# Linear attention and two MLPs on one core: state decays from the copied last column, gated low halves on GpSimd, another order of VectorE at mixing

## The chip, the core and the metric

The kernel runs on one core of a Trainium2 chip. Its engines are TensorE (PE in the profile), VectorE (DVE), ScalarE (ACT), GpSimd (POOL) and SyncE (SP), which here only starts DMAs. Each has its own queue of instructions; between them stand waits on semaphores. The metric is the time of one execution on the device in microseconds (us).

## What is computed

Three layers, one behind the other, for 4 batches of 768 tokens and 384 features (8 heads of 48):

```python
f = 1.0 / (1.0 + np.exp(-f_logit))
for t in range(S):
    state = f[:, :, t, :, None] * state + np.einsum('bhd,bhe->bhde', k[:, :, t], v[:, :, t])
    y[:, :, t] = np.einsum('bhd,bhde->bhe', q[:, :, t], state)
...
h = xt @ U @ V                      # mixes tokens; xt is x with features first
u = x + h.transpose(0, 2, 1)
x2 = u + np.maximum(u @ w_ch1, 0.0) @ w_ch2
...
```

The third layer is a gated MLP (`w_in`, a GELU, a norm, `w_sg` over tokens, `w_out`). The change doesn't touch it.

## The kernel before

The attention takes each batch in six chunks of 128 tokens, 24 chunks in all, each for all four pairs of heads at once. For a chunk the forget gates become a running product along the tokens. `scan` makes it as 1/decay (`growth`, four instructions); `grow_k` multiplies k by it (semaphore `kd_done`); `decay_q` makes the decay itself out of `growth` in `fkq` (`decay_done`) and multiplies q by it (`qd_done`). TensorE makes `scores` of k and q in PSUM, `mask` multiplies them on VectorE by a triangle into SBUF, and `output_of` (lines 786 and 808) makes the outputs and the chunk's sum of k and v (`y_done`). `update_state` adds the old state to that sum and multiplies by the decay at the chunk's last column. Before, that factor is a tile `fade`, made by GpSimd as last column x `minus_blocks`, a mask of -1 in the two diagonal blocks of a pair of heads and 0 elsewhere. Outside these blocks the sums in PSUM hold the zeros that were put there at the start.

Every fp32 product of the MLPs is made of three: each operand is split in a high half (rounded to fp32r) and a low half (the rest), and `matmul_split` (lines 47 to 49) multiplies high x high, high x low and low x high. ScalarE makes high halves, VectorE the low halves of what is computed (`mix`, `uT_l`, `hid_l`, `x_l`), GpSimd the low halves of the weights U, V, w1 (4 groups of 3 pieces) and w2 (12 pieces), counted by `w_lo`.

The order is written out by hand on each engine. `alone` attends to the first batch's six chunks with nothing beside it but fillers on TensorE. Then a phase (a, b, c) attends to chunk c of batch a and works at the first MLP of batch b = a - 1; its matmul tiles ("hid" 0 to 11 of one half, then "x2") are shared out by `BEFORE` and `BEHIND`, so many tiles before and behind the chunk's output. Each tile of 384 columns goes to one of four PSUM banks and needs the bank of the tile four places earlier to be emptied. With c = 0 a phase begins with the mixing: `mix_x` (U), the halves of `mix`, `spread_mixed` (V, six tiles, lines 692 and 694), six additions to `xT` (`uT_added`), their halves, and then the first hidden tiles. Chunk 6 is that of the first mixing; chunk 7 stands beside hidden tiles 7 to 11.

Two waits set the work around the change: TensorE's `spread_mixed` waits for the low half of `mix`, which VectorE makes behind everything that `phase` puts ahead of it; and SyncE loads the next chunk into one of three places only when the earlier one is free.

## Time and profile before

| | |
|---|---|
| median of 3 timed runs | 722.68 us (721.9 to 723.0) |
| profiled execution | 721.16 us |
| its span on the core | 718.4 us |
| TensorE busy | 696.8 us, 97% |
| VectorE busy | 410.3 us, 57% |
| ScalarE busy | 238.8 us, 33% |
| GpSimd busy | 121.9 us, 17% |

The span is shorter than the execution's time by what lies around it. Busy shares are means over stages: the lone attention lasts until about 55 us, the phases with attention until about 360 us, the last batch's first MLP until about 425 us, and the third layer fills the rest. Matmuls overlap in the records, so a busy TensorE may still work slowly: one matmul with 384 columns is shown as 0.33 us at full clock, and such matmuls then start some 0.17 us apart.

### The profile page before, as it was taken

The page shows a single profiled execution, that of the slowest core. Times are in us where ns is not written, and L with a number is a line of the kernel's source. Part 1 is how long each engine was busy: PE and PEld are TensorE (multiplying, and loading weights), DVE is VectorE, ACT ScalarE, POOL GpSimd, SP SyncE. Part 2 cuts the span into 40 slices and gives each one's busy share as a digit, 9 for nine tenths or more (in the row PEclk, how much of TensorE's full clock was granted, in tenths as well). Part 3 has the DMA queues.
Part 4 walks back from the last instruction along what each step waited for, and adds up shares of the span by engine and source line. Part 5 has one row for each costly group of instructions (what it writes and reads, how often), then busy time and mean ns, then how long its engine had stood idle before and what let it go on. Part 6 is the DMA issues. An engine that isn't in the chain of part 4 may idle for free. (4 is left out here: it accounts for less than half of the span.)

```text
span 718.4 us, 13214 instructions
## 1 busy us (share of the span) xinstructions
PE 696.8 (97%) x5537; PEld 667.5 (93%) x5537; DVE 410.3 (57%) x726; ACT 238.8 (33%) x432; POOL 121.9 (17%) x138
## 2 busy tenths in 40 slices
PE   8986999999999999999999999899999999999997
PEld 8976889999999999999999999899989999998996
DVE  6998755646745656656625322286563656556244
ACT  4564722423422424423403313064124104313310
POOL 2224831000011000011100302134022103203000
PEclk9999999999999999999999999999999999999999
DMA  7893111211211212110002200160030021001001
GB/s 207 252 288 90 54 56 54 88 54 54 87 55 54 88 54 87 54 55 28 35 2 78 82 29 34 51 246 1 20 113 1 1 75 58 1 23 45 2 0 67
DMA packets 28300, 48.84 MB, mean 68 GB/s; under 512 B 3024, under 2 KB 14288, under 8 KB 28240
## 3 DMA queue, kind: packets, MB, share of 16 engines
q1 hardware_dynamic: 25040, 43.27, 19.6%
q10 hardware_dynamic: 3200, 4.72, 1.9%
q8 instruction: 44, 0.72, 0.4%
q14 instruction: 16, 0.13, 0.1%
HBM read 38.54 MB, written 9.44 MB: 67 GB/s over the span
## 5 line engine op out<-in xcount | busy, mean ns | idle before, releaser
L47 PE MATMUL ps_m<-uT_h,w_h 128*128 128x384 f32 x288 | 98.5, 342 | 2.1 <-DVE hid_l L522 2.1
L47 PE MATMUL ps_m<-hid_h,w_h 128*128 128x384 f32 x288 | 98.4, 342 | 0.0
L49 PE MATMUL ps_m<-uT_h,w_l 128*128 128x384 f32 x288 | 96.9, 337 | 0.0
L48 PE MATMUL ps_m<-uT_l,w_h 128*128 128x384 f32 x288 | 96.8, 336 | 0.0
L49 PE MATMUL ps_m<-hid_h,w_l 128*128 128x384 f32 x288 | 96.4, 335 | 0.0
L48 PE MATMUL ps_m<-hid_l,w_h 128*128 128x384 f32 x288 | 96.2, 334 | 0.0
L522 DVE SCALAR_TENSOR_TENSOR hid_l<-ps_m,hid_h 128x384 fp32r<-128x384 f32 x96 | 52.1, 555 | 65.4 <-ACT hid_h L41 65.4
L41 ACT ACTIVATE hid_h<-ps_m 128x384 fp32r<-128x384 f32 x96 | 46.9, 490 | 106.6 <-PE ps_m L49 106.2
L292 POOL TENSOR_TENSOR fade<-minus_blocks,fkq 112x384 f32<-112x384 f32 x20 | 26.8, 1340 | 232.1 <-DVE fkq L561 232.1
L47 PE MATMUL psum<-w_sgT_h,vn_h 128*128 128x384 f32 x192 | 64.1, 334 | 0.0
L48 PE MATMUL psum<-w_sgT_l,vn_h 128*128 128x384 f32 x192 | 64.1, 334 | 0.0
L49 PE MATMUL psum<-w_sgT_h,vn_l 128*128 128x384 f32 x192 | 64.1, 334 | 0.0
L1246 DVE SCALAR_TENSOR_TENSOR spatial<-psum,gain,bias 128x384 f32<-128x384 f32 x32 | 19.7, 616 | 68.8 <-PE psum L49 64.4
L47 PEld LDWEIGHTS ps_m<-uT_h,w_h 128*128 128x128 f32 x288 | 54.5, 189 | 3.4 <-DVE hid_l L522 2.4
L47 PEld LDWEIGHTS ps_m<-hid_h,w_h 128*128 128x128 f32 x288 | 54.1, 188 | 1.8 <-issue 0.6
L48 PEld LDWEIGHTS ps_m<-uT_l,w_h 128*128 128x128 f32 x288 | 54.5, 189 | 0.0
L49 PEld LDWEIGHTS ps_m<-uT_h,w_l 128*128 128x128 f32 x288 | 54.5, 189 | 0.0
L48 PEld LDWEIGHTS ps_m<-hid_l,w_h 128*128 128x128 f32 x288 | 54.1, 188 | 0.0
L49 PEld LDWEIGHTS ps_m<-hid_h,w_l 128*128 128x128 f32 x288 | 54.0, 188 | 0.0
L516 DVE TENSOR_TENSOR stage<-ps_m,uT_h 128x384 f32<-128x384 f32 x24 | 13.3, 554 | 71.2 <-PE ps_m L49 71.2
L41 ACT ACTIVATE gated_h<-gated 128x384 fp32r<-128x384 f32 x32 | 16.8, 525 | 82.7 <-DVE gated L1254 82.7
L546 DVE TENSOR_TENSOR_SCAN growth<-fkq,cap 112x128 f32<-112x128 f32 x96 | 40.4, 482 | 3.0 <-ACT fkq L347 3.0
(156 smaller groups left out, 1466.5 us busy)
## 6 DMA issues: line engine op xcount, KB each, us to landing
fkq<-fkq_dram SPq DMA_DIRECT2D x72, 224.0 KB, 2.8
v<-v_rows_dram SPq DMA_DIRECT2D x24, 256.0 KB, 3.6
w_raw<-moe_w_ch_dram SPq DMA_DIRECT2D x8, 576.0 KB, 6.3
x_dram<-stage ACTq DMA_DIRECT2D x8, 576.0 KB, 3.0
out_dram<-o_sb SPq DMA_DIRECT2D x24, 192.0 KB, 1.9
x_a<-x_dram SPq DMA_DIRECT2D x2, 1152.0 KB, 5.6
w_sgT_raw<-moe_w_sgT_dram SPq DMA_DIRECT2D x6, 384.0 KB, 5.2
x_b<-x_dram SPq DMA_DIRECT2D x2, 1152.0 KB, 8.1
```

The lines of the kernel that those rows point to most:

```text
L41: return nc.scalar.activation(out, src, func)
L47: nc.tensor.matmul(out, lh, rh, start=start, stop=False)
L48: nc.tensor.matmul(out, lh, rl, start=False, stop=False)
L49: return nc.tensor.matmul(out, ll, rh, start=False, stop=stop)
L292: nc.gpsimd.tensor_tensor(fade[:, n % 2, :, :], spread(minus_blocks[:, :], 1, HP), last.to_broadcast([ROWS, HP, 2 * D]), ALU.mult).then_in ...
L516: nc.vector.tensor_tensor(x2, src, hi, ALU.add).then_inc(x2_added, 1)
L522: nc.vector.scalar_tensor_tensor(out=hid[1][:, i, :], in0=src, scalar=0.0, in1=hid[0][:, i, :].bitcast(F32), op0=ALU.max, op1=ALU.subtract ...
L546: nc.vector.tensor_tensor_scan(growth[:, hp, :], fkq[:, n % RING, 0, hp, :], cap[:, :], 1.0, ALU.mult, ALU.min).then_inc(scan_done, 1)
L1246: nc.vector.scalar_tensor_tensor(out=spatial[:, i % 2, :], in0=src[:, 0:NT], scalar=gain[:, tile:tile + 1], in1=bias[:, cols], op0=ALU.mul ...
```

## The change

1. The decay of the state. GpSimd's `fade` and VectorE's `minus_blocks` go. GpSimd's other instruction for the same chunk, a copy of the decay's last column into `ends` (112x4, so far for the largest decay at the end), stays, and VectorE multiplies by `ends` itself, read 96 times over.
2. GpSimd's low halves. U's waits for `kd_done` 5, V's is cut in two that wait for `kd_done` 6 and 7 (so each starts when `grow_k` ends and `mask` begins), w1's first group waits for `qd_done` 7 (two pieces) and for the first tile of the spreading (the third piece), its second and third groups for the fifth addition. TensorE waits in the first hidden tiles for each piece of the first group as it comes to it.
3. VectorE's order. At the mixing `grow_k` moves behind the low half of `mix`; in other chunks it moves behind the first, and `mask` behind the second of the tiles "before".
4. ScalarE's order. The high half of w1's second group moves from chunk 5 to the first mixing, ahead of `mix`; with c = 0 `exp(n + 2)` moves behind the halves of u^T.

```diff
             def load_f(n):
                 if n >= RING:
                     sp.wait_ge(qd_done, n - RING + 1)
-                    sp.wait_ge(fade_done, states_after(n - RING))
                     sp.wait_ge(ends_done, n - RING + 1)
...
-            def fade_of(n):
+            def ends_of(n):
                 pool.wait_ge(decay_done, n + 1)
-                last = fkq[:, n % RING, 0, :, P - 1:P]
-                if n % NC < NC - 1:
-                    unless_first(pool, state_done, states_after(n - 2) if n >= 2 else 0)
...
-                    nc.gpsimd.tensor_tensor(fade[:, n % 2, :, :], spread(minus_blocks[:, :], 1, HP),
-                                            last.to_broadcast([ROWS, HP, 2 * D]), ALU.mult).then_inc(fade_done, 1)
                 nc.gpsimd.tensor_copy(ends[:, n, :], fkq[:, n % RING, 0, :, P - 1]).then_inc(ends_done, 1)
...
             for n in range(CHUNKS):
-                fade_of(n)
+                ends_of(n)
                 if n == 3:
+                    pool.wait_ge(kd_done, 5)
                     lo_of_U()
                 if n == 4:
-                    lo_of_V()
+                    pool.wait_ge(kd_done, 6)
+                    lo_of_V(0)
+                if n == 5:
+                    pool.wait_ge(kd_done, 7)
+                    lo_of_V(1)
                 if n == NC:
-                    lo_of_w1(0)
-                    pool.wait_ge(filled, G_MIX + 1)
-                    lo_of_w1(1)
-                    lo_of_w1(2)
+                    pool.wait_ge(qd_done, 7)
+                    lo_of_w1(0, (0, 1))
+                    pool.wait_ge(filled, G_UT + 1)
+                    lo_of_w1(0, (2,))
+                    pool.wait_ge(uT_added, 5)
+                    lo_of_w1(1, range(CT))
+                    lo_of_w1(2, range(CT))
...
-                if attending and n + 2 < CHUNKS:
-                    exp(n + 2)
                 if c == 0:
+                    if a == 1:
+                        hi_of_w1(1)
                     evacuate(b, MIX)
...
+                if attending and n + 2 < CHUNKS:
+                    exp(n + 2)
...
-                nc.vector.memset(minus_blocks[:, :], 0.0).then_inc(blocks_zero, 1)
-                dve.wait_ge(blocks_zero, 1)
-                nc.vector.memset(minus_blocks[0:D, 0:D], -1.0).then_inc(blocks_zero, 1)
-                nc.vector.memset(minus_blocks[64:ROWS, D:2 * D], -1.0).then_inc(blocks_zero, 1)
...
-                dve.wait_ge(fade_done, states_after(n))
+                dve.wait_ge(ends_done, n + 1)
...
-                nc.vector.tensor_tensor(old, new, fade[:, n % 2, :, :], ALU.mult).then_inc(state_done, 1)
+                last = ends[:, n, :].rearrange("p (j o) -> p j o", o=1).to_broadcast([ROWS, HP, 2 * D])
+                nc.vector.scalar_tensor_tensor(out=old, in0=new, scalar=-1.0, in1=last,
+                                               op0=ALU.mult, op1=ALU.mult).then_inc(state_done, 1)
...
                 if goes_on:
                     scan(n + 1)
-                    grow_k(n + 1)
                 if c == 0:
                     evacuate(b, MIX)
+                    if goes_on:
+                        grow_k(n + 1)
                     mixed_parts(b)
-                if attending:
-                    mask(n)
-                if c == 0:
+                    if attending:
+                        mask(n)
                     for item in UTS[3:6]:
                         evacuate(b, item)
-                for item in before:
+                for i, item in enumerate(before):
                     evacuate(b, item)
+                    if c and goes_on and i == 0:
+                        grow_k(n + 1)
+                    if c and attending and i == 1:
+                        mask(n)
...
-                        if b == 0 and c == 0:
-                            pe.wait_ge(w_lo, w1_lo(i // 3))
+                        if b == 0:
+                            pe.wait_ge(w_lo, w1_lo(0) - CT + 1 + c)
```

Three places in the order that this gives. First VectorE at the first mixing, before (growth is the scan of chunk 7, fkq<-fkq,growth is `grow_k`, L532 and L528 are low halves, L538 and L534 the additions):

```order
68 L590 TENSOR_TENSOR x_l<-ps_m,x_h 128x384 [waits x_hi]
69 L546 SCALAR_TENSOR_TENSOR growth<-fkq,cap 112x128 [waits decay_done,gate_done]
70 L546 SCALAR_TENSOR_TENSOR growth<-fkq,cap 112x128 x3
71 L553 TENSOR_TENSOR fkq<-fkq,growth 112x512 [waits k_in1,scan_done]
72 L532 TENSOR_TENSOR mix<-ps_m,mix 64x384 [waits hi_done]
73 L538 TENSOR_TENSOR xT<-ps_m,xT 128x384 [waits filled] x3
74 L532 TENSOR_TENSOR uT_l<-xT,uT_h 128x384 [waits hi_done]
75 L538 TENSOR_TENSOR xT<-ps_m,xT 128x384 [waits filled]
76 L532 TENSOR_TENSOR uT_l<-xT,uT_h 128x384 [waits hi_done] x2
77 L538 TENSOR_TENSOR xT<-ps_m,xT 128x384 [waits filled] x2
```

and now:

```order
65 L588 TENSOR_TENSOR x_l<-ps_m,x_h 128x384 [waits x_hi]
66 L542 SCALAR_TENSOR_TENSOR growth<-fkq,cap 112x128 [waits decay_done,gate_done]
67 L542 SCALAR_TENSOR_TENSOR growth<-fkq,cap 112x128 x3
68 L528 TENSOR_TENSOR mix<-ps_m,mix 64x384 [waits hi_done]
69 L549 TENSOR_TENSOR fkq<-fkq,growth 112x512 [waits k_in1,scan_done]
70 L534 TENSOR_TENSOR xT<-ps_m,xT 128x384 [waits filled] x3
71 L528 TENSOR_TENSOR uT_l<-xT,uT_h 128x384 [waits hi_done]
72 L534 TENSOR_TENSOR xT<-ps_m,xT 128x384 [waits filled]
73 L528 TENSOR_TENSOR uT_l<-xT,uT_h 128x384 [waits hi_done] x2
74 L534 TENSOR_TENSOR xT<-ps_m,xT 128x384 [waits filled] x2
```

`grow_k` has changed places with the low half of `mix`; the rest stands as it did.

Next GpSimd from the low half of V to the third group of w1, before:

```order
22 L303 TENSOR_TENSOR V_l<-V_raw_l,V_h 128x768 [waits w_hi]
23 L294 COPY ends<-fkq 112x4 [waits decay_done]
24 L292 TENSOR_TENSOR fade<-minus_blocks,fkq 112x384 [waits state_done,decay_done]
25 L294 COPY ends<-fkq 112x4
26 L310 TENSOR_TENSOR w_l<-w_raw,w_h 128x384 [waits w_hi]
27 L310 TENSOR_TENSOR w_l<-w_raw,w_h 128x384 x2
28 L310 TENSOR_TENSOR w_l<-w_raw,w_h 128x384 [waits w_hi,filled]
29 L310 TENSOR_TENSOR w_l<-w_raw,w_h 128x384 x2
30 L310 TENSOR_TENSOR w_l<-w_raw,w_h 128x384 [waits w_hi]
31 L310 TENSOR_TENSOR w_l<-w_raw,w_h 128x384 x2
```

and now:

```order
14 L294 TENSOR_TENSOR V_l<-V_raw_l,V_h 128x384 [waits w_hi,kd_done]
15 L284 COPY ends<-fkq 112x4 [waits decay_done]
16 L294 TENSOR_TENSOR V_l<-V_raw_l,V_h 128x384 [waits w_hi,kd_done]
17 L284 COPY ends<-fkq 112x4 [waits decay_done]
18 L301 TENSOR_TENSOR w_l<-w_raw,w_h 128x384 [waits w_hi,qd_done]
19 L301 TENSOR_TENSOR w_l<-w_raw,w_h 128x384
20 L301 TENSOR_TENSOR w_l<-w_raw,w_h 128x384 [waits w_hi,filled]
21 L301 TENSOR_TENSOR w_l<-w_raw,w_h 128x384 [waits w_hi,uT_added]
22 L301 TENSOR_TENSOR w_l<-w_raw,w_h 128x384 x2
23 L301 TENSOR_TENSOR w_l<-w_raw,w_h 128x384 [waits w_hi]
24 L301 TENSOR_TENSOR w_l<-w_raw,w_h 128x384 x2
```

V stands in two parts around a copy of `ends`, the fade is gone, and the nine pieces of w1 wait for VectorE's and TensorE's progress (`qd_done`, `filled`, `uT_added`) at three points.

Last VectorE in chunk 7, before (scores<-ps_sc is the mask, hid_l the low halves of the hidden tiles):

```order
87 L590 TENSOR_TENSOR x_l<-ps_yu,x_h 128x384 [waits x_hi]
88 L546 SCALAR_TENSOR_TENSOR growth<-fkq,cap 112x128 [waits decay_done,gate_done]
89 L546 SCALAR_TENSOR_TENSOR growth<-fkq,cap 112x128 x3
90 L553 TENSOR_TENSOR fkq<-fkq,growth 112x512 [waits k_in2,scan_done]
91 L573 TENSOR_TENSOR scores<-ps_sc,causal 128x1024 [waits const_ready,y_done,scores_done]
92 L522 SCALAR_TENSOR_TENSOR hid_l<-ps_m,hid_h 128x384 [waits hi_done] x5
```

and now:

```order
84 L588 TENSOR_TENSOR x_l<-ps_yu,x_h 128x384 [waits x_hi]
85 L542 SCALAR_TENSOR_TENSOR growth<-fkq,cap 112x128 [waits decay_done,gate_done]
86 L542 SCALAR_TENSOR_TENSOR growth<-fkq,cap 112x128 x3
87 L518 SCALAR_TENSOR_TENSOR hid_l<-ps_m,hid_h 128x384 [waits hi_done]
88 L549 TENSOR_TENSOR fkq<-fkq,growth 112x512 [waits k_in2,scan_done]
89 L518 SCALAR_TENSOR_TENSOR hid_l<-ps_m,hid_h 128x384 [waits hi_done]
90 L569 TENSOR_TENSOR scores<-ps_sc,causal 128x1024 [waits const_ready,y_done,scores_done]
91 L518 SCALAR_TENSOR_TENSOR hid_l<-ps_m,hid_h 128x384 [waits hi_done] x3
```

The low half of hidden tile 7 follows the scans at once; `grow_k` stands one, and the mask two tiles further back.

## Rows read from the trace of the kernel before

**Rows 1.** The page, part 1: busy us (share of the span) xinstructions of each engine

```profile
PE 696.8 (97%) x5537; PEld 667.5 (93%) x5537; DVE 410.3 (57%) x726; ACT 238.8 (33%) x432; POOL 121.9 (17%) x138
```

**Rows 2.** Waits: engine, tile and line, for whom: us in total, times, longest us

```profile
PE ps_m L692 <- DVE mix L532: 6.8, 4, 4.9
...
PE ps_m L739 <- DVE cap L502: 2.1, 1, 2.1
...
PE ps_yu L786 <- issue: 1.6, 1, 1.6
```

**Rows 3.** Timeline of DVE, attention alone: start us, us, instructions, idle before and releaser

```profile
24.66 0.56 DVE L586 TENSOR_TENSOR state<-state,fade 112x384 f32<-112x384 f32 x1
...
31.81 1.27 DVE L586 TENSOR_TENSOR state<-state,fade 112x384 f32<-112x384 f32 x1
...
39.67 2.08 DVE L586 TENSOR_TENSOR state<-state,fade 112x384 f32<-112x384 f32 x1
```

**Rows 4.** Timeline of POOL, 30 to 95 us

```profile
31.66 1.00 POOL L299 TENSOR_TENSOR U<-U_raw,U 128x384 fp32r<-128x384 f32 x1
...
39.52 1.81 POOL L303 TENSOR_TENSOR V_l<-V_raw_l,V_h 128x768 fp32r<-128x768 f32 x1
...
55.34 5.93 POOL L310 TENSOR_TENSOR w_l<-w_raw,w_h 128x384 fp32r<-128x384 f32 x6
...
81.34 12.59 POOL L316 TENSOR_TENSOR w_l<-w_raw,w_h 128x384 fp32r<-128x384 f32 x12
```

**Rows 5.** Timeline of PE, the first mixing

```profile
63.56 0.68 PE L692 MATMUL ps_m<-V_h,mix 128*128 128x384 f32 x1 [4.88 <-DVE mix L532]
...
67.63 0.42 PE L47 MATMUL ps_m<-uT_h,w_h 128*128 128x384 f32 x1
```

**Rows 6.** Timeline of ACT, around the first mixing

```profile
53.28 1.15 ACT L41 ACTIVATE w_h<-w_raw 128x1152 fp32r<-128x1152 f32 x1
...
57.97 0.63 ACT L342 ACTIVATE fkq<-fkq 112x512 f32<-112x512 f32 x1 [1.95 <-DMA fkq<-fkq_dram]
```

**Rows 7.** Timeline of DVE, the first mixing

```profile
56.53 5.65 DVE L546 TENSOR_TENSOR_SCAN growth<-fkq,cap 112x128 f32<-112x128 f32 x4
...
62.94 0.56 DVE L532 TENSOR_TENSOR mix<-ps_m,mix 64x384 fp32r<-64x384 f32 x1
```

**Rows 8.** Windows: us, PE busy (x), granted clock, DMA share, GB/s

```profile
55.00:70.00 15.00, 10.12 (x61) 0.89 0.32 81
```

**Rows 9.** Timelines of PE (three lines) and DVE, chunk 7

```profile
82.23 0.44 PE L47 MATMUL ps_m<-uT_h,w_h 128*128 128x384 f32 x1
...
90.88 0.69 PE L47 MATMUL ps_m<-uT_h,w_h 128*128 128x384 f32 x1 [2.11 <-DVE hid_l L522]
...
94.06 0.53 PE L786 MATMUL ps_yu<-fkq,state 112*32 112x128 f32 x8
...
83.87 3.99 DVE L546 TENSOR_TENSOR_SCAN growth<-fkq,cap 112x128 f32<-112x128 f32 x4
87.89 1.33 DVE L553 TENSOR_TENSOR fkq<-fkq,growth 112x512 f32<-112x512 f32 x1
89.15 1.21 DVE L573 TENSOR_TENSOR scores<-ps_sc,causal 128x1024 f32<-128x1024 f32 x1
```

**Rows 10.** Timelines of PE (two lines) and DVE, mixing of the second batch

```profile
174.13 0.41 PE L692 MATMUL ps_m<-V_h,mix 128*128 128x384 f32 x1 [0.87 <-DVE mix L532]
...
176.76 0.45 PE L47 MATMUL ps_m<-uT_h,w_h 128*128 128x384 f32 x1
...
171.31 1.36 DVE L546 TENSOR_TENSOR_SCAN growth<-fkq,cap 112x128 f32<-112x128 f32 x4
172.70 0.69 DVE L553 TENSOR_TENSOR fkq<-fkq,growth 112x512 f32<-112x512 f32 x1
173.42 0.56 DVE L532 TENSOR_TENSOR mix<-ps_m,mix 64x384 fp32r<-64x384 f32 x1
```

**Rows 11.** The page, part 5: the group of hid_l, busy us, mean ns of one

```profile
L522 DVE SCALAR_TENSOR_TENSOR hid_l<-ps_m,hid_h 128x384 fp32r<-128x384 f32 x96 | 52.1, 555 | 65.4 <-ACT hid_h L41 65.4
```

More of the change, by code:

```diff
@@ L83, in attention_and_first_mlp @@
         state = sb("state", [ROWS, HP, 2 * D])
-        fade = sb("fade", [ROWS, 2, HP, 2 * D])
-        minus_blocks = sb("minus_blocks", [ROWS, 2 * D])
         ends = sb("ends", [ROWS, CHUNKS, HP])
@@ L96, in attention_and_first_mlp @@
         f_in, k_in, qv_in = [[sem(f"{n}_in{i}") for i in range(RING)] for n in ("f", "k", "qv")]
-        consts_zero, const_ready, blocks_zero = sem("consts_zero"), sem("const_ready"), sem("blocks_zero")
+        consts_zero, const_ready = sem("consts_zero"), sem("const_ready")
         exp_done, gate_done, scan_done = sem("exp_done"), sem("gate_done"), sem("scan_done")
@@ L101, in attention_and_first_mlp @@
         kd_done, qd_done = sem("kd_done"), sem("qd_done")
-        fade_done, ends_done = sem("fade_done"), sem("ends_done")
+        ends_done = sem("ends_done")
         scores_done, kd_turned = sem("scores_done"), sem("kd_turned")
@@ L199, in w2_piece @@
             return w[:, 3 * i:3 * i + 3, :]
-        U_LO, V_LO = 1, 2
+        U_LO, V_LO = 1, 3
         def w1_lo(i):
@@ L283, in constants @@
                     .then_inc(const_ready, 1)
-            def fade_of(n):
+            def ends_of(n):
                 pool.wait_ge(decay_done, n + 1)
-                last = fkq[:, n % RING, 0, :, P - 1:P]
-                if n % NC < NC - 1:
-                    unless_first(pool, state_done, states_after(n - 2) if n >= 2 else 0)
-                    if n == 0:
-                        pool.wait_ge(blocks_zero, 3)
-                    nc.gpsimd.tensor_tensor(fade[:, n % 2, :, :], spread(minus_blocks[:, :], 1, HP),
-                                            last.to_broadcast([ROWS, HP, 2 * D]), ALU.mult).then_inc(fade_done, 1)
                 nc.gpsimd.tensor_copy(ends[:, n, :], fkq[:, n % RING, 0, :, P - 1]).then_inc(ends_done, 1)
@@ L299, in lo_of_U, with lo_of_V, lo_of_w1 @@
                 nc.gpsimd.tensor_tensor(lo, U_raw_parts[:, :, :, 1, :], hi.bitcast(F32), ALU.subtract).then_inc(w_lo, 1)
-            def lo_of_V():
+            def lo_of_V(half):
                 pool.wait_ge(w_hi, 2)
-                nc.gpsimd.tensor_tensor(Vs[1][:, :], V_raws[1][:, :], Vs[0][:, :].bitcast(F32),
+                cols = slice(half * NT, (half + 1) * NT)
+                nc.gpsimd.tensor_tensor(Vs[1][:, cols], V_raws[1][:, cols], Vs[0][:, cols].bitcast(F32),
                                         ALU.subtract).then_inc(w_lo, 1)
-            def lo_of_w1(i):
+            def lo_of_w1(i, parts):
                 pool.wait_ge(w_hi, 3 + i)
-                for c in range(CT):
+                for c in parts:
                     raw, hi, lo = [w1_piece(w, i)[:, c, :] for w in (w1_raw, w1_h, w1_l)]
@@ L319, in _ @@
             for n in range(CHUNKS):
-                fade_of(n)
+                ends_of(n)
                 if n == 3:
+                    pool.wait_ge(kd_done, 5)
                     lo_of_U()
                 if n == 4:
-                    lo_of_V()
-                if n == NC:
-                    lo_of_w1(0)
-                    pool.wait_ge(filled, G_MIX + 1)
-                    lo_of_w1(1)
-                    lo_of_w1(2)
+                    pool.wait_ge(kd_done, 6)
[3 more added lines that the diff above has]
+                    lo_of_V(1)
+                if n == NC:
+                    pool.wait_ge(qd_done, 7)
[5 more added lines that the diff above has]
+                    lo_of_w1(2, range(CT))
                 if n == NC + 1:
-                    lo_of_w1(3)
+                    lo_of_w1(3, range(CT))
                     for i in range(4):
@@ L427, in alone @@
                         hi_of_w1(0)
-                    if n == 5:
-                        hi_of_w1(1)
                 keep_xT(NC - 1)
@@ L462, in phase @@
                             rows_of_kd(n)
+                if attending and n + 2 < CHUNKS:
+                    exp(n + 2)
+                if c == 0:
                     if b:
```

## The prediction

> **What bounds the kernel now.** I read the page first: TensorE is busy for 97% of the span [rows 1]. The change leaves all of TensorE's matmuls as they are, so only its idle time and its slow stretches can be won. Next, TensorE's waits, where the reader is to see how little there is: 6.8 us in four waits for VectorE's low half of the mixed rows (one of them 4.9 us), 2.1 us at the start, 1.6 us ahead of one attention output [rows 2], and 2.11 us at 90.88 for a bank that VectorE empties [rows 9]. Apart from the later waits for mix, 1.9 us in three, all lie in the first 100 us. Then I read VectorE and GpSimd side by side around them.
>
> In the stage that attends alone, VectorE's product of state and fade takes 0.56 us as a rule, but 1.27 us at 31.81 and 2.08 us at 39.67 [rows 3]. GpSimd's low half of U runs from 31.66 for 1.00 us, that of V from 39.52 for 1.81 us [rows 4]: both products end 0.4 us behind the end of GpSimd's instruction. At the first mixing the four scans for chunk 7 take 5.65 us [rows 7] instead of 1.36 us [rows 10], while GpSimd makes six low halves of w1 of 0.99 us each from 55.34 to 61.27 [rows 4]. That is 1.41 us a scan: one GpSimd piece and one scan of 0.34 us in turn. Behind the scans stand grow_k and then the low half of mix (62.94), for which TensorE sits idle for 4.88 us until 63.56 [rows 5, 7]. The same comes at 83.87: scans 3.99 us, grow_k 1.33 instead of 0.69 us, within GpSimd's run of twelve pieces of w2 from 81.34 to 93.93 [rows 4, 9, 10]. But the mask, which reads PSUM, takes 1.21 us in the middle of that run [rows 9], no longer than its 1024 columns need. So VectorE's instructions with two inputs in SBUF stop for GpSimd, and those with one in PSUM do not. Over the 15 us that hold the longest wait the mean granted clock is 0.89 of full speed [rows 8]: for a few us TensorE is at the lower of its two levels, 1.2 of 2.4 GHz.
>
> **The sum, part by part.** Times in the trace of before stay as coordinates.
>
> Fades. Twenty GpSimd products go, none on the path by itself. VectorE's product keeps its place and becomes a three-operand one with ends read repeatedly. I cost it at nothing: hid_l, of that form, size and with a PSUM input, takes 555 ns [rows 11], the plain product 0.56 us [rows 3]. How the repeated input reads is in no row, so the bounds are wide on the slow side: nothing, and the 0.13 us by which the form is longer at 512 columns a row (0.69 us for grow_k, [rows 10]) in each of four states of the lone stage, 0.5 us. The wait for ends_done is for a copy made one chunk earlier, so it costs nothing. Three memsets fewer before the constant on which TensorE's first instruction waits [rows 2]: between 0 and 0.5 us, I take 0.2 us, since GpSimd's selects end nearly as late.
>
> U and V. Their low halves now start when grow_k has ended, beside the mask, which is in PSUM and 1.2 us long; U is 1.00 us and each half of V 0.9 us, so both fit. The two products return to 0.56 us: 0.71 + 1.52 = **2.2 us** [rows 3]. It is on the path: in this stage each chunk goes from the state product through scan, grow_k, mask and output back to the state, and TensorE's fillers no longer cover it (1.6 us of idle ahead of one output [rows 2]). Bounds 1.7 to 2.3 with that.
>
> First mixing. Two pieces of w1, 0.99 us each, start behind q's decay of chunk 6. Before, that decay and a fade (none of which is left) stood ahead of 55.34 [rows 4], so I put the start at about 54.6 and the end at 56.6, when the scans start (56.53); at 55.34 they would cost the scans less than 1 us, and the high half of mix is not there before 58.1. The scans then take 1.4 us, the low half of mix stands ahead of grow_k, and ScalarE no longer takes exp(8), which waits for its DMA until 57.97, ahead of the high half of mix. Its own new task there, the high half of a w1 piece, is 1.15 us [rows 6]; from the end of x_h at some 56.0 it fits ahead of the end of the mixing product, some 57.6. So this mixing should look like the later ones: there TensorE starts 0.71 us after the start of VectorE's low half and comes to its first hidden product 2.63 us later [rows 10]. TensorE's scores end at 58.68 (63.56 less 4.88 [rows 5]); with 0.2 us of wait the spreading starts at 58.86 and the hidden products at 61.49, against 67.63 [rows 5]: **6.1 us**, of which 1.4 us is the low clock (4.07 against 2.63 us). Bounds 5.0 to 6.2. grow_k, 0.69 us [rows 10], fits between the low half of mix and the first addition, which waits for TensorE's start and its first pair.
>
> A new wait there. The second piece group of w1 now waits for the fifth addition: the first starts at about 59.5, and five additions and three low halves at some 0.48 us each end at 63.3. It needs 3 x 0.99 us, 66.3; hidden tile 3 is due on TensorE at 61.49 + 27 x 0.18 = 66.3 (36 matmuls take from 82.23 to 88.77, 0.18 us each [rows 9]). In between VectorE has the low halves of u^T for the second half, two SBUF inputs each, 0.5 us. If one of them gets in between, the third piece ends at 66.9. I take a loss of **0.7 us**. Bounds 0, and 3.2 us where all of them go ahead and the clock sags a little. Behind the waiting GpSimd stand w1's third group (due 7 us later), the ends of chunk 7 and w2: they have slack.
>
> The Trainium skill (SBUF — State Buffer, "Who interferes with whom") states that a VectorE instruction with two SBUF inputs and a GpSimd one that reads SBUF exclude each other for their whole length, and whichever issues first blocks the other. The scans and the unharmed mask agree. By it that loss is 0.7 us, by mere sharing of speed it would be some 0.3 us.
>
> Chunk 7, beside hidden tiles 7 to 11. GpSimd's run of low halves is not gated, and still covers the scans: 3.99 us. But the low half of hidden tile 7 now follows the scans at once, 5.6 us behind TensorE's start at 82.23, ready at 6.2, and TensorE wants that bank after its 36 matmuls, at 6.3 to 6.5 us: the wait of 2.11 us at 90.88 and the low clock behind it go (nine matmuls take 3.18 us to the output at 94.06, a tile at full speed 1.6 us) [rows 9]. The mask comes later instead: 5.6 + 0.5 (hid_l) + 1.3 (grow_k, still blocked) + 0.5 (hid_l) + 1.2 (mask) = 9.1 us, while TensorE has done five tiles at 8.0. Output starts at 9.2 against 11.83 us (94.06 [rows 9]); I add 0.1 for the clock in the output: **2.7 us**, with a new idle time of about 1.1 us ahead of the output. Bounds: 1.2 (the clock sags after it), 4.1 (no new wait).
>
> Later mixings. TensorE idles 0.87 us [rows 10]. grow_k (172.70 to 173.42) leaves the place ahead of the low half of mix, which can start up to 0.72 us earlier; the idle time allows that: 0.7 us less, twice; the last has no attention and 0.15 us of wait. **1.4 us**, bounds 0.9 to 1.4. In the other chunks grow_k and mask are delayed by one and two tiles of 1.6 us; output is due after five tiles, 8.0 us, and the mask is done at about 5.6 (two tiles 3.2, both halves 1.1, mask 1.2): free, with 2.4 us to spare.
>
> Sum: 0.2 + 2.2 + 6.1 - 0.7 + 2.7 + 1.4 = **11.9 us**. The profiled execution took 721.16 us (span 718.4), so 709.3; the median of the three timed runs is 722.68, 1.5 us above it. I forecast the median, **710.8 us**.
>
> **Rivals.** (1) GpSimd's deferred pieces are late: hidden tile 3 waits 3.2 us, 2.5 more than in the sum, the clock falls for it (1.4 us), and again behind the wait for the mask of chunk 7 (1.5 us): 5.4 us less gain, about 716 us. For it: each piece now starts only when VectorE is far into its chain, where 0.1 us was the slack. Against: a single VectorE instruction in the way costs 0.5 us. (2) It does not do what it says, as the scans were slow for another reason, the DMA traffic of the first 60 us: then U, V and the scans stay slow and only the orders help, 0.7 x 3 + some 2 us: about 718.5. Against: from 83.87 on the scans are as slow with little DMA. (3) Better: VectorE's halves never meet the pieces and the mask is in time: 11.9 + 0.7 + 1.4 = 14.0, about 708.7. (4) Slower: the several waits of about 1 us that replace two long ones, in the hidden tiles from 66 to 100, leave TensorE at its low level. At that level nine matmuls take 3.2 instead of 1.6 us [rows 9], so 26.6 us there (13.3 us of work at full speed) cost 13.3 us and turn the gain into a loss of 1.4 us: it decides from there, about 724 to 727. Against: over the whole 15 us that hold the idle time of 4.88 us the mean clock was 0.89 [rows 8], and the slow stretch cost 1.4 us, not 13.
>
> **Chances.** Forecast 0.68, (1) 0.15, (2) 0.04, (3) 0.10, (4) 0.03. A measurement of this kernel tells 0.2%, 1.4 us, from no change. Faster 0.96, within it 0.01, slower 0.03. The range takes in (1), (3) and the ends of the terms (the low ends add up to 5.6, the high ones to 14.5, of which not all come at once): 707.0 to 716.5.
>
> **What would show it.** Right: the state products of the lone stage all near 0.56 us; the four scans of chunk 7 at 1.4 us; TensorE's longest wait for the low half of mix under 0.5 us and its clock at full speed over the first mixing; the scans of chunk 8 still about 4 us; a TensorE wait of 0.5 to 1 us ahead of hidden tile 3 (for GpSimd's w_l) and of about 1.1 us ahead of the output of chunk 7; waits for mix of 0.2 us later. Wrong: scans of chunk 7 still long, a wait for w_l of 2 us or more, or slow matmuls between 60 and 100 us.

## The result, and the profile after

The changed kernel takes 718.76 us (median of five runs, 717.8 to 719.2) against 722.68 us before (five runs, 721.9 to 723.8): a ratio of 0.9942, with a 95% interval of 0.9927 to 0.9956. It is 3.9 us faster, where 11.9 us and 710.8 us (707.0 to 716.5) were forecast. The profiled execution took 718.93 us, with a span of 715.1 us against 718.4.

The page of the changed kernel, part 1 (busy us, share, instructions of each engine), beside [rows 1]:

```profile
PE 698.5 (98%) x5537; PEld 668.1 (93%) x5537; DVE 408.7 (57%) x723; ACT 237.9 (33%) x432; POOL 104.7 (15%) x119
```

The twenty fades are gone from GpSimd (19 instructions fewer, as V is cut in two). TensorE has the same 5537 matmuls.

The waits of TensorE (engine, tile and line, for whom: us in total, times, longest), beside [rows 2]:

```profile
PE ps_m L47 <- DVE hid_l L518: 5.3, 1, 5.3
...
PE ps_m L741 <- POOL causal L278: 2.0, 1, 2.0
...
PE ps_m L694 <- DVE mix L528: 0.5, 3, 0.2
PE ps_m L47 <- POOL w_l L301: 0.4, 1, 0.4
```

The waits for mix fell from 6.8 to 0.5 us, the one at the start from 2.1 to 2.0, and the new one for w_l is small. But there is now one wait of 5.3 us for hid_l, where before had 2.11 us [rows 9]. It is read from VectorE's and GpSimd's timelines. First what went as meant: the state products, GpSimd's halves of U and V, and the first mixing (start us, us, instructions, idle before and releaser; VectorE, GpSimd, then TensorE and ScalarE), beside [rows 3 to 7].

```profile
24.88 0.56 DVE L583 SCALAR_TENSOR_TENSOR state<-state,ends 112x384 f32<-112x384 f32 x1
...
32.03 0.56 DVE L583 SCALAR_TENSOR_TENSOR state<-state,ends 112x384 f32<-112x384 f32 x1
...
54.52 1.36 DVE L542 TENSOR_TENSOR_SCAN growth<-fkq,cap 112x128 f32<-112x128 f32 x4
56.15 0.56 DVE L528 TENSOR_TENSOR mix<-ps_m,mix 64x384 fp32r<-64x384 f32 x1 [0.27 <-ACT mix L41]
56.74 0.69 DVE L549 TENSOR_TENSOR fkq<-fkq,growth 112x512 f32<-112x512 f32 x1
...
35.15 1.00 POOL L289 TENSOR_TENSOR U<-U_raw,U 128x384 fp32r<-128x384 f32 x1 [4.00 <-DVE fkq L549]
...
52.62 1.98 POOL L301 TENSOR_TENSOR w_l<-w_raw,w_h 128x384 fp32r<-128x384 f32 x2
...
56.76 0.44 PE L694 MATMUL ps_m<-V_h,mix 128*128 128x384 f32 x1
...
59.47 0.44 PE L47 MATMUL ps_m<-uT_h,w_h 128*128 128x384 f32 x1
...
64.80 0.41 PE L47 MATMUL ps_m<-uT_h,w_h 128*128 128x384 f32 x1 [0.38 <-POOL w_l L301]
...
53.91 1.16 ACT L41 ACTIVATE w_h<-w_raw 128x1152 fp32r<-128x1152 f32 x1
```

The state products of the lone attention are all at 0.56 us. The scans of chunk 7 take 1.36 instead of 5.65 us, the low half of mix stands ahead of grow_k, and TensorE is at its first hidden product at 59.47 instead of 67.63.

Now chunk 7, beside [rows 9], in the same columns: TensorE, then VectorE, then GpSimd. The second VectorE line is the first of the four scans by itself.

```profile
74.69 0.44 PE L47 MATMUL ps_m<-uT_h,w_h 128*128 128x384 f32 x1
...
86.56 0.69 PE L47 MATMUL ps_m<-uT_h,w_h 128*128 128x384 f32 x1 [5.33 <-DVE hid_l L518]
...
89.73 0.66 PE L788 MATMUL ps_yu<-fkq,state 112*32 112x128 f32 x8
...
76.33 9.72 DVE L542 TENSOR_TENSOR_SCAN growth<-fkq,cap 112x128 f32<-112x128 f32 x4
...
76.33 8.77 DVE L542 TENSOR_TENSOR_SCAN growth<-fkq,cap 112x128 f32<-112x128 f32 x1
...
85.98 0.53 DVE L518 SCALAR_TENSOR_TENSOR hid_l<-ps_m,hid_h 128x384 fp32r<-128x384 f32 x1
86.42 0.68 DVE L549 TENSOR_TENSOR fkq<-fkq,growth 112x512 f32<-112x512 f32 x1
...
87.49 1.21 DVE L569 TENSOR_TENSOR scores<-ps_sc,causal 128x1024 f32<-128x1024 f32 x1
...
70.29 2.97 POOL L301 TENSOR_TENSOR w_l<-w_raw,w_h 128x384 fp32r<-128x384 f32 x3
73.22 11.60 POOL L307 TENSOR_TENSOR w_l<-w_raw,w_h 128x384 fp32r<-128x384 f32 x12
```

The reader is to see that the first scan, asked for at 76.33, ends at 85.10: 0.3 us after GpSimd's run of twelve pieces has ended at 84.82. It didn't get in ahead of any of the eight pieces that came behind the one running. In before the four scans took 3.99 us inside the same run [rows 9]. Hid_l stands behind the scans now, so TensorE idles 5.33 us, and then runs at its low level.

Windows of the changed kernel (us, busy us and instructions of PE, PEld, DVE, ACT, POOL, granted clock, DMA share, GB/s), beside [rows 8]:

```profile
55.00:70.00 15.00, 14.54 (x133) 13.05 (x132) 14.60 (x25) 10.37 (x20) 8.19 (x8) 1.00 0.29 73
75.00:95.00 20.00, 14.67 (x132) 13.54 (x131) 17.34 (x17) 7.45 (x14) 10.53 (x12) 0.83 0.10 29
...
84.90:91.70 6.80, 5.14 (x49) 4.58 (x53) 6.03 (x13) 2.51 (x5) 0.00 (x0) 0.51 0.01 2
...
460.00:463.40 3.40, 3.40 (x10) 2.58 (x10) 0.07 (x1) 0.94 (x2) 0.00 (x0) 0.53 0.99 300
```

The first mixing is at full speed now (0.89 before). From 84.90 to 91.70 TensorE has 0.51 of 2.4 GHz, its lower level: the clock fell while it idled from 81.2 to 86.56. A second slow stretch, at 460, lies in a part that the change leaves alone. It costs 3.40 x (1 - 0.53) = 1.6 us. It stands behind an idle time of TensorE at the start of the third layer (PEq is TensorE's own queue; after, then before), which before has too, with full clock for the 5 us behind it (window of before):

```profile
459.28 0.47 PE L47 MATMUL psum<-w_in_h,x_a_h 128*128 128x512 f32 x1 [2.23 <-PEq L58]
...
464.18 0.47 PE L47 MATMUL psum<-w_in_h,x_a_h 128*128 128x512 f32 x1 [2.20 <-PEq L58]
...
464.18:469.18 5.00, 5.00 (x22) 4.15 (x23) 0.88 (x2) 2.28 (x3) 0.74 (x2) 1.00 1.01 331
```

The mixings of the second and third batch, TensorE's start, beside [rows 10]; the third line is of the third batch:

```profile
169.88 0.41 PE L694 MATMUL ps_m<-V_h,mix 128*128 128x384 f32 x1 [0.18 <-DVE mix L528]
...
172.51 0.44 PE L47 MATMUL ps_m<-uT_h,w_h 128*128 128x384 f32 x1
...
378.98 0.41 PE L694 MATMUL ps_m<-V_h,mix 128*128 128x384 f32 x1 [0.15 <-DVE mix L528]
```

In before the last of these stands at 383.93:

```profile
383.93 0.41 PE L692 MATMUL ps_m<-V_h,mix 128*128 128x384 f32 x1 [0.15 <-DVE mix L532]
```

So 4.95 us are gained by there, less 1.6 us at 460: some 3.3 us, as between the two spans. In the table each difference is between a start in before and the same start in the changed kernel.

| stage of the trace | forecast, us | measured, us | from |
|---|---|---|---|
| start, U and V | 2.4 | 2.0 | start of the scans of chunk 7, 56.53 to 54.52 |
| first mixing | 6.1 | 6.1 | 67.63 to 59.47 is 8.16, less the 2.0 |
| new wait at hidden tile 3, up to chunk 7 | -0.7 | -0.6 | 82.23 to 74.69 is 7.54, less 8.16 |
| chunk 7, with its slow stretch | 2.7 | -4.0 | 174.13 to 169.88 is 4.25, less 7.54 and the 0.69 of this mixing's wait |
| later mixings | 1.4 | 1.4 | 0.87 to 0.18 us of idle time, twice |

### The profile page after: what moved, and what is told of

The parts are those of the page before. It is cut to its first block and busy times, and to the rows that moved or that the text cites. A ratio compares the mean times of both kernels' runs of the same rounds, so it can differ in the third digit from the quotient of the medians.

```text
span 715.1 us, 13180 instructions
## 1 busy us (share of the span) xinstructions
PE 698.5 (98%) x5537; PEld 668.1 (93%) x5537; DVE 408.7 (57%) x723; ACT 237.9 (33%) x432; POOL 104.7 (15%) x119
## 5 line engine op out<-in xcount | busy, mean ns | idle before, releaser
L284 POOL COPY ends<-fkq 112x4 f32<-112x4 f32 x24 | 17.0, 710 | 289.4 <-DVE fkq L557 289.4
```

The costliest lines, as they stand in the source:

```text
L284: nc.gpsimd.tensor_copy(ends[:, n, :], fkq[:, n % RING, 0, :, P - 1]).then_inc(ends_done, 1)
```

## The experiments

Two theories stood against each other at first. By A, GpSimd's run holds the scans, and behind them hid_l. By B, the scans are slow for another reason, or the loss lies elsewhere. A piece is one of GpSimd's low halves (128 x 384, 0.97 us). The text calls it a hold when a scan waits through several pieces, and turns when it waits for the piece that is running and gets in behind it. Runs 3 to 6, 9 to 11 and 13 to 16 are single executions; the medians of before on the same chips were 722.0 to 723.3 us.

**1. The wait that is missing.** GpSimd's last nine pieces of w2 wait until grow_k of chunk 8 is done.

```diff
                     for i in range(4):
+                        if i == 1:
+                            pool.wait_ge(kd_done, NC + 3)
                         lo_of_w2(i)
```

> The changed kernel with one wait more: GpSimd's second to fourth group of w2's low halves waits for grow_k of chunk 8 (kd_done 9), so that none of them lies beside the four scans of that chunk. Theory A (the 9.7 us of the scans at 76.33 is time behind GpSimd's back-to-back pieces, and TensorE's 5.3 us wait and its 6.8 us of low clock follow from it): scans 1.4 us, no wait for hid_l, no low clock there: 5.3 + 3.4 us less up to this point, at most 8.7 us below the changed kernel, less about 1 us if the later pieces hold the next products: 710 to 712 us. Theory B (the scans wait for something else, as the gate of ScalarE or the chunk's data): scans as long as now, 718.8 us, and w2 later, so 719 or more.

Measured: 709.27 us (708.7 to 710.3), a ratio to before of 0.9824 (0.981 to 0.9837), span 705.2 us. Its timelines of VectorE and GpSimd:

```profile
76.03 1.36 DVE L544 TENSOR_TENSOR_SCAN growth<-fkq,cap 112x128 f32<-112x128 f32 x4
...
83.51 1.42 DVE L557 TENSOR_TENSOR growth<-growth,fkq 112x512 f32<-112x512 f32 x1
84.97 1.39 DVE L559 SCALAR_TENSOR_TENSOR fkq<-growth,fkq 112x512 f32<-112x512 f32 x1
...
78.52 10.14 POOL L307 TENSOR_TENSOR w_l<-w_raw,w_h 128x384 fp32r<-128x384 f32 x9 [2.67 <-DVE fkq L551]
```

and its windows:

```profile
75.00:95.00 20.00, 20.00 (x186) 19.18 (x186) 15.13 (x26) 9.43 (x18) 11.45 (x11) 1.00 0.22 61
451.03:456.03 5.00, 5.00 (x22) 4.15 (x23) 0.88 (x2) 2.28 (x3) 0.74 (x2) 1.00 1.01 328
```

TensorE is busy for the whole of 75 to 95. From its first hidden product of chunk 7 to the output there are 8.02 us (74.39 to 82.41), against 15.04 us in the changed kernel (74.69 to 89.73). The wait for hid_l and the slow stretch are gone: 9.5 us for one wait on GpSimd, against 710 to 712 us expected. This is the best version, and it beats both kernels. The third layer starts at 451.03 here, and its second slow stretch is gone too (second window). By the traces 7.9 of the 9.5 us come in chunk 7 (74.69 to 378.98 in the changed kernel against 74.39 to 370.75, the third batch's mixing), the rest is that stretch. It isn't shown that the gate removed it. TensorE idles 2.2 us ahead of the third layer in every run, but over the 5 us behind it the mean clock is 0.66 in the changed kernel and runs 3, 6, 9, 10, 11, 15 and 16, and 1.00 in before and all others. Run 6 has no wait for hid_l and still has the stretch. What decides it stays open.

**2. One part alone.** Before, with only the decay by ends: no fade and no minus_blocks, and with them the waits for the fade are gone (VectorE waits for `ends_done` instead). The orders and all other waits are as they were.

```diff
-                nc.vector.tensor_tensor(old, new, fade[:, n % 2, :, :], ALU.mult).then_inc(state_done, 1)
+                nc.vector.scalar_tensor_tensor(out=old, in0=new, scalar=-1.0, in1=last,
+                                               op0=ALU.mult, op1=ALU.mult).then_inc(state_done, 1)
```

> The kernel before with the first part of the change alone: state decays by ends, no fade, no minus_blocks. Theory A (no fade lies on the path): within 0.7 us of the kernel before, state products 0.56 us where no low half of U or V runs, still 1.3 and 2.1 us where one does. Rival: the broadcast input costs 0.1 us or more in each of 20 states, or taking 1.3 us out of GpSimd's queue ahead of w2 moves its pieces against the scans of chunk 8 and changes their 4.0 us by several us either way: then TensorE's wait for hid_l of 2.1 us changes with it.

Measured: 726.68 us (724.6 to 727.8), a ratio of 1.0066 (1.0051 to 1.0082): slower than before. The waits for mix fell to 5.4 us, but the scans of chunk 8 were held, as in the changed kernel. That is the rival of the expectation. The first scan alone (start us, us), then TensorE's wait:

```profile
82.11 8.58 DVE L534 TENSOR_TENSOR_SCAN growth<-fkq,cap 112x128 f32<-112x128 f32 x1
```

```profile
PE ps_m L47 <- DVE hid_l L510: 7.0, 1, 7.0
```

With the fade of 1.34 us gone from ahead of the run, the hold appeared although VectorE's order and GpSimd's waits ahead of the run were not changed. The scans were asked for 0.4 us into a piece here, and 0.6 us in before.

**3 and 4. Does it hang on the moment? Does it hang on reading?** Run 3 is the changed kernel with an idle fill of 128 x 512 by GpSimd ahead of the run, so that the scans are asked for at another moment within a piece. Run 4 replaces the low halves of w2 by fills with zeros: they write the same tiles and read nothing, and the low part of w2 is missing from the result.

```diff
                 if n == NC + 1:
+                    nc.gpsimd.memset(idle[:, 0:512], 0.0)
                     lo_of_w1(3, range(CT))
```

> The changed kernel with a fill of a spare tile of 512 columns on GpSimd ahead of the fourth group of w1's low halves, which moves its whole run by some 0.5 us. Theory A1 (where in a piece the first scan asks decides whether it is let in after that piece or held for the whole run: it asked 0.21 us into a piece in the changed kernel and 0.60 us in the kernel before): now it asks some 0.7 us in and is let in, scans about 4 us, TensorE's wait below 2 us, and the time some 3 to 5 us less. Theory A2 (a long run of pieces holds it whatever the moment): scans about 10.2 us, TensorE's wait about 5.8 us, 719 us or more.

> The changed kernel with w2's low halves left out: GpSimd fills the same tiles with zeros instead, twelve instructions that write and read nothing in SBUF. If it is GpSimd's reading that holds VectorE's scans, they take 1.4 us although the fills lie beside them. If any GpSimd instruction on SBUF holds them, the scans are held until the fills end (some 0.4 us each, 5 us in all from about 73.2), so by 1 to 2 us.

Measured: 718.28 us for run 3; scans 10.18 us, wait for hid_l 5.8 us. It is a hold, and moving the moment to 0.8 us into a piece has not undone it. Run 4 took 709.48 us, but nine of the fills ended at 76.78, when the scans (76.63, 1.36 us) had hardly begun. It doesn't tell what a fill does beside a scan, so two more runs put both kinds of work squarely beside the scans.

**5 and 6. Fills and true pieces, started with the scans.** In both GpSimd's run for w2 waits for the low half of x of chunk 8, behind which the scans stand; run 5 makes fills (the low part of w2 is missing from the result), run 6 the true low halves.

```diff
+                    pool.wait_ge(x_lo, NC + 1)
                     for i in range(4):
                         lo_of_w2(i)
```

> As the run with zeros for w2's low halves, but now the fills wait for the low half of x of chunk 6 (x_lo 7), which VectorE makes straight ahead of the scans for chunk 8: nine fills of 0.37 us follow one another from the first scan on. If only an instruction of GpSimd that reads SBUF holds a scan, the four scans take 1.4 us beside them. If any does, they are held to the end of the nine, some 3.3 us, and take some 4.7 us.

> The counterpart with the true low halves of w2 behind the same wait: twelve pieces of 0.97 us, started together with the first scan. Theory A (back-to-back pieces hold the scans until the run ends): the scan that is on its way goes first or shares, and the rest are held for about 11 us, as long a hold as can be: TensorE waits some 8 us for hid_l and the time is 721 to 724 us. Theory B (a hold needs GpSimd to be ahead, and whoever comes first keeps the turn): four scans in 1.4 us, GpSimd behind them, 709 to 711 us.

Measured: 709.98 us (fills) and 710.73 us (true halves). Timelines of VectorE and GpSimd, run 5:

```profile
76.87 1.36 DVE L543 TENSOR_TENSOR_SCAN growth<-fkq,cap 112x128 f32<-112x128 f32 x4
...
77.01 4.39 POOL L307 MEMSET w_l<- 128x384 f32 x12 [3.24 <-DVE x_l L589]
```

and run 6, with two of its scans by themselves:

```profile
75.73 3.70 DVE L543 TENSOR_TENSOR_SCAN growth<-fkq,cap 112x128 f32<-112x128 f32 x4
...
77.17 1.17 DVE L543 TENSOR_TENSOR_SCAN growth<-fkq,cap 112x128 f32<-112x128 f32 x1
78.27 1.17 DVE L543 TENSOR_TENSOR_SCAN growth<-fkq,cap 112x128 f32<-112x128 f32 x1
...
85.17 1.38 DVE L558 SCALAR_TENSOR_TENSOR fkq<-growth,fkq 112x512 f32<-112x512 f32 x1
...
75.90 14.23 POOL L307 TENSOR_TENSOR w_l<-w_raw,w_h 128x384 fp32r<-128x384 f32 x12 [3.25 <-DVE x_l L589]
```

Fills leave the scans alone (1.36 us, while four of the fills run), so it is GpSimd's reading of SBUF that stops them. The true pieces stop them too, but where the run begins beside the scans, piece and scan take turns: 1.17 us a scan, as in before. Neither expectation for run 6 came true: not the hold of 11 us, nor the scans at 1.4 us, though 710.73 us lies in the range of the second. So there are two regimes, turns and hold, and GpSimd's reading beside the scans is needed for either. With turns the stage takes 8.40 us (74.10 to the output at 82.50), with 0.31 us of idle time ahead of the output.

**7 and 8. What the other parts are worth.** The gated kernel of run 1 with the fades kept (7), and with grow_k and the mask in their old place in all chunks but those of the mixings (8).

```diff
-                last = ends[:, n, :].rearrange("p (j o) -> p j o", o=1).to_broadcast([ROWS, HP, 2 * D])
-                nc.vector.scalar_tensor_tensor(out=old, in0=new, scalar=-1.0, in1=last,
-                                               op0=ALU.mult, op1=ALU.mult).then_inc(state_done, 1)
+                nc.vector.tensor_tensor(old, new, fade[:, n % 2, :, :], ALU.mult).then_inc(state_done, 1)
```

```diff
-                for i, item in enumerate(before):
-                    evacuate(b, item)
-                    if c and goes_on and i == 0:
-                        grow_k(n + 1)
-                    if c and attending and i == 1:
-                        mask(n)
+                if c and goes_on:
+                    grow_k(n + 1)
+                if c and attending:
+                    mask(n)
+                for item in before:
+                    evacuate(b, item)
```

> The gated kernel with the fades of the kernel before (GpSimd's product of the last column and minus_blocks, and VectorE's plain product with it). Theory A (the fades never lay on the path, and the first part of the change is worth nothing by itself): within 0.8 us of the gated kernel, 709.3. Rival: the 1.3 us in front of each group of GpSimd's pieces makes those late: then TensorE waits for w_l ahead of hidden tiles, 1 us or more, and 710.5 to 713.

> The gated kernel with grow_k and mask back at their old places in the chunks that are not beside a mixing (straight behind the scans). Theory A (that order only mattered where the scans were held): the low half of hidden tile 7 comes 1.9 us later, but there is 3 us to spare once the scans take 1.4 us: within 0.8 us of the gated kernel. Rival: the order is worth something in all 17 such chunks, 0.1 us or more each: 711 us or more.

Measured: 710.00 us (709.8 to 710.8) and 709.57 us (709.4 to 709.7) against 709.27 us (708.7 to 710.3) of run 1. With the gate in place the decay by ends is worth 0.7 us by the medians, which the ratios (0.9835 and 0.9824, intervals of 0.003) hardly tell from nothing, and the new order in the other chunks nothing that these runs can tell. Neither was measured without the gate.

**9 to 11, 15, 16. The moment within a piece.** The changed kernel with fills of 128, 256, 384, 640 and 768 columns in the place of run 3's.

> The changed kernel with GpSimd's run of w1 and w2 low halves moved by a fill of 128 columns, some 0.15 us. So far the first scan of chunk 8 was held for the whole run when it asked 0.21 and 0.76 us into a piece. Theory A1 (the moment within a piece decides): some of the three steps of this series lets it in (scans near 4 us, TensorE's wait below 1 us). Theory A2 (any moment in this run holds it): scans 9.5 to 10.2 us, TensorE's wait 5 to 6 us.

> As the run with 128 columns, moved by some 0.3 us: near 4 us for the scans if the moment within a piece decides and this is a good one, 9.5 to 10.2 us if any moment of this run holds them.

> As the run with 128 columns, moved by some 0.4 us: near 4 us for the scans if the moment within a piece decides and this is a good one, 9.5 to 10.2 us if any moment of this run holds them.

> The changed kernel with a fill of 128 x 640 ahead of the run, some 0.6 us. Luck of the moment: the scans are asked for about 0.6 us into a piece, the moment of the kernel before, and take turns: 3.5 to 4.5 us, no wait of TensorE for hid_l, 710 to 713 us. Something else: held, 9 to 11 us, 718 to 720 us.

> The same with 128 x 768, some 0.75 us, the scans about 0.5 us into a piece. Luck of the moment: turns are possible, 710 to 713 us. Something else: held, 9 to 11 us, 718 to 720 us.

| kernel | scans asked for, us into a piece | four scans, us | wait for hid_l, us | time, us |
|---|---|---|---|---|
| 256 columns (10) | 0.0 | 9.91 | 5.5 | 719.1 |
| 128 columns (9) | 0.1 | 9.84 | 5.4 | 719.7 |
| changed kernel | 0.2 | 9.72 | 5.3 | 718.8 |
| 768 columns (16) | 0.5 | 10.38 | 6.0 | 718.0 |
| 640 columns (15) | 0.6 | 10.27 | 5.9 | 719.7 |
| 512 columns (3) | 0.8 | 10.18 | 5.8 | 718.3 |
| 384 columns (11) | 0.8 | 10.08 | 5.7 | 719.3 |

All seven are held. (The moment is the scans' start less the start of the piece that runs then, at 0.97 us a piece.) In the changed kernel no placing tried gives turns, 0.6 us, before's own moment, among them.

**12. The gate alone.** Before, with only the wait of run 1.

> The kernel before with nothing but the gate of the best version: GpSimd's second to fourth group of w2's low halves waits for grow_k of chunk 8. Theory A (the w2 run is a cost of its own, apart from the change): scans of chunk 8 at 1.4 us, TensorE's wait of 2.1 us there and 3.4 us at low clock (1.7 us) gone, 718.0 to 718.8 us. Together with the changed kernel's 718.8 and the gated one's 709.3 this splits the 13 us: the change without its loss in chunk 8 is then worth 9.3 us. Rival: the gate moves w2 into the next products and gains nothing net, 721 us or more.

Measured: 718.54 us (717.6 to 720.5), a ratio of 0.9953 (0.9937 to 0.997). From the first hidden product of chunk 7 to the output 8.02 us pass instead of 11.83. Before took 722.39 us beside it, so the gate is worth 3.9 us on before and 9.5 us on the changed kernel. With the gate in both, all the rest of the change is worth 718.54 - 709.27 = 9.3 us. The forecast for everything but chunk 7 was 11.9 - 2.7 = 9.2 us.

**13 and 14. Was before's turn-taking a property of before?** Before, with a fill of 128 and of 256 columns by GpSimd (0.20 and 0.31 us) ahead of its run.

```diff
                 if n == NC + 1:
+                    nc.gpsimd.memset(idle[:, 0:128], 0.0)
                     lo_of_w1(3)
```

> The kernel before with a fill of a 128 x 128 tile of GpSimd's ahead of the last three pieces of the first weight, 0.2 us, so that the run of 15 pieces stands 0.1 to 0.2 us later against the scans. If before's turn-taking (scans of chunk 8 3.99 us) is a lucky placing of the request within a piece, it can turn into a hold here: scans 8 to 11 us, TensorE waits 3 to 6 us for hid_l, time 3 to 6 us above before. If it belongs to something else in the kernel before (the product of minus_blocks ahead of the run), the scans stay at 3.5 to 4.5 us and the time within 1 us of before.

> The same with 256 columns, 0.3 us. Luck of the moment: either of hold (8 to 11 us) and turns (3.5 to 4.5 us). Something else: turns again.

Measured: 728.40 and 727.79 us, against 723.33 us for before beside them. The waits of TensorE in run 13, and its first scan alone (start us, us):

```profile
PE ps_m L47 <- DVE hid_l L524: 7.9, 1, 7.9
PE ps_m L694 <- DVE mix L534: 6.8, 4, 4.9
```

```profile
84.72 9.47 DVE L548 TENSOR_TENSOR_SCAN growth<-fkq,cap 112x128 f32<-112x128 f32 x1
```

A fifth of a microsecond of harmless work ahead of the run turned 3.99 us of scans into a hold and made before 5.1 us slower. So before's fades, waits and order, which were all kept, are not enough for turns. The scans were asked for 0.5 and 0.4 us into a piece in runs 13 and 14, and 0.6 us in before. The timed runs of before, 721.9 to 723.8 us, all lie well below runs 13 and 14.

## Why the prediction was wrong

**The step that failed** is the term for chunk 7: "GpSimd's run of low halves is not gated, and still covers the scans: 3.99 us." Forecast was a gain of 2.7 us; measured was a loss of 4.0 us. The scans took 9.72 us, and the first was held for the rest of the run. That hid_l and TensorE follow the scans was right; the price of the scans was wrong. Runs 6 and 1 show it: with turns the stage takes 8.40 us, with no GpSimd beside the scans 8.02 us, and the forecast was 9.2 us; held it is 15.04 us. Even with turns the term was off: 0.31 us of idle time ahead of the output where 1.1 were forecast. The bounds of this term, 1.2 to 4.1, let the clock and the mask vary and never the scans, and the time lies 2.3 us above the top of the range, 716.5 us. Of the 8.6 us between the sum (11.9) and the spans (3.3), 6.7 are this term.

**A term that isn't in the sum** is the slow stretch at 460, 1.6 us. The prediction says that apart from the later waits for mix all of TensorE's waits lie in the first 100 us; it passed over the 2.20 us at 464.18, and so never asked what the clock does behind it.

The sign of the error could be read in before. The prediction took the 5.65 us of scans at the first mixing [rows 7] as "one GpSimd piece and one scan of 0.34 us in turn", by dividing by four. The single scans of that group in before's timeline of VectorE say otherwise:

```profile
56.53 1.09 DVE L546 TENSOR_TENSOR_SCAN growth<-fkq,cap 112x128 f32<-112x128 f32 x1
...
57.55 4.01 DVE L546 TENSOR_TENSOR_SCAN growth<-fkq,cap 112x128 f32<-112x128 f32 x1
...
61.48 0.39 DVE L546 TENSOR_TENSOR_SCAN growth<-fkq,cap 112x128 f32<-112x128 f32 x1
...
83.87 0.71 DVE L546 TENSOR_TENSOR_SCAN growth<-fkq,cap 112x128 f32<-112x128 f32 x1
84.51 1.17 DVE L546 TENSOR_TENSOR_SCAN growth<-fkq,cap 112x128 f32<-112x128 f32 x1
```

The first was let in, the second held for four pieces, until GpSimd's run was over at 61.27. At 83.87 the same kernel has turns of 1.17 us. The mean of 1.41 us is neither. Both regimes stood in before's trace, and a bound of the term by the end of GpSimd's run would have taken in the hold: in the changed kernel the run ends at 84.82 and the first scan at 85.10.

**U and V** (forecast 2.2): right. The second state product still comes 0.2 us later than in before (24.88 and 24.66), the scans of chunk 7 come 2.0 us earlier. All state products between are at 0.56 us, so the product with the repeated input costs no more than the plain one. **Start** (forecast a gain of 0.2, measured a loss of 0.2): wrong by the one trace, but too small to judge. In the changed kernel and its shifted versions, which are alike up to there, the scans of chunk 7 start anywhere from 53.86 to 55.09. **First mixing** (6.1 and 6.1): right, by the steps given. Scans 1.36 us, TensorE's start at 56.76, 2.71 us from there to the first hidden product (forecast 2.63), clock 1.00. **The new wait** (0.7): it came, at hidden tile 3, for w_l, and is 0.4 us. VectorE's low halves of u^T there were slowed by the pieces, three in 3.57 us, but let in. **Later mixings** (1.4 and 1.4): right. **Grow_k and mask in the other chunks** at nothing: with the gate in place, run 8 finds nothing.

**The rivals.** That GpSimd's deferred pieces are late (1) didn't happen: one wait of 0.4 us. That the scans were slow for a DMA reason (2) is refuted by the changed kernel's own rows, where the state products take 0.56 and the scans of chunk 7 1.36 us, and by runs 1 and 5; that its time, 718.5 us, is near is chance. The better case (3) didn't come either. Runs 1 and 5 come near its time (709.3 and 710.0 us against 708.7), but with other work on GpSimd, and the wait for w_l stays (0.3 us). The low clock (4) came for 6.8 us, but behind one long idle time and not behind several short waits. TensorE was busy for 5.14 us of it, so it cost some 5.14 x (1 - 0.51) = 2.5 us, against some 1.6 us for before's slow stretch in this chunk.

**The Trainium skill** (SBUF — State Buffer, "Who interferes with whom") states that two SBUF inputs on VectorE exclude a GpSimd instruction that reads SBUF, and not one that only writes it. Runs 5 and 6 agree: 1.36 us beside fills, 3.70 us beside reads. The same page of the Trainium skill, "SBUF: two separate sides", states that whoever starts first has the shared ports for the whole instruction. Here the scan waited through nine instructions of GpSimd's (8.77 us beside pieces of 0.97 us). So by the rows the block lasts as long as GpSimd's unbroken run in one regime, and as long as its single instruction in the other.

**What stays open** is what chooses the regime. The moment within a piece doesn't decide it by itself: 0.6 us gave turns in before and a hold in run 15; 0.2 us let the first scan of the first mixing in after one piece in before, and held that of chunk 8 in the changed kernel, where 0.0 to 0.8 us were all held. In run 6, where GpSimd's run began while the scans were under way, there were turns; in run 1 VectorE's decay products, asked for 5 us into a run, had turns too (1.42 and 1.39 us instead of 0.69). DMA traffic and the size of the pieces weren't varied.

## What to carry to other kernels

Where VectorE has a critical instruction with two SBUF inputs, don't price it by the mean that it shows beside GpSimd's work: price it by the end of GpSimd's unbroken run, and take the cheap case only as the other bound. Split a group of equal instructions into single ones before dividing, since 5.65 us in four was 1.09, 4.01 and twice 0.39. And when all but one of GpSimd's runs get a wait, look at the one that is left: here a single wait on grow_k was worth 9.5 us, more than twice the whole change, some 7.9 us of it by ending the hold.

## What the runs showed of the hardware

- A VectorE scan with two SBUF inputs can be held over many back-to-back GpSimd instructions that read SBUF: 8.77 us over nine pieces in the changed kernel, 9.47 us in run 13. In before and in run 6 it gets in after every piece, at 1.17 us a scan.
- A delay of GpSimd's run by a fill of 0.2 us changed one regime into the other in before (723.3 to 728.4 us); seven placings in the changed kernel didn't.
- TensorE idles 2.2 us ahead of the third layer in every run, but only in the changed kernel and seven of its variants does the clock then fall to the lower level (0.53 over 3.40 us, a cost of 1.6 us); in before it stays at 1.00.
- GpSimd fills of the same tiles beside the same scans cost them nothing: 1.36 us with and without.
